# Expert tiles: the rows' transposes moved next to those of h, and the up product regrouped by part

### Which function is being tuned?

```python
logits = x @ w_gate
e_idx = np.argmax(logits, axis=1)
...
for e in range(E):                      # E = 8, D = 512, F = 1024, 1536 tokens
    mask = e_idx == e
    h = np.maximum(x[mask] @ w1[e], 0.0)
    ye = h @ w2[e]
    out[mask] = gate_w[mask, None] * eom[mask, e, None] * ye
```

### What does the change do?

On TensorE the transposes of the rows of tile i + 2 move from ahead of the down product of tile i to behind it, directly ahead of the transposes of h. The up product waits first for xe_hi alone, makes in each half the eight products with xe_hi first and the four with xe_lo last, and waits for xe_lo between them in the first half. On VectorE the remainder of the rows is taken after the weighing. The number of matmuls and transposes is the same.

```diff
@@ VectorE, tile(i)
                 relu_half(i + 1)
+                weigh(i)
                 rows_lo(i + 2)
-                weigh(i)
                 hidden_lo(i + 1)
@@ TensorE
             def up(i, slot, k):
 
-                pe.wait_ge(xe_done, i + 1)
+                pe.wait_ge(xe_hi_done, i + 1)
                 pe.sem_inc(passed_pe, 1)
                 for c in range(2):
                     pe.wait_ge(w1_split, PIECES * k + c + 1)
                     pe.sem_inc(passed_pe, 1)
                     for kd in range(KD):
-                        rows = slice(kd * P, (kd + 1) * P)
                         a = kd * FE + c * FE_HALF
-                        last = split_product(ps[:, 1 + c, :], (xe_hi[:, rows], xe_lo[:, rows]),
-                                             (w1_sb[:, 2 * slot, a:a + FE_HALF], w1_sb[:, 2 * slot + 1, a:a + FE_HALF]),
-                                             kd == 0, kd == KD - 1)
+                        for part in range(2):
+                            nc.tensor.matmul(ps[:, 1 + c, :], xe_hi[:, kd * P:(kd + 1) * P],
+                                             w1_sb[:, 2 * slot + part, a:a + FE_HALF],
+                                             start=(kd == 0 and part == 0), stop=False)
+                    if c == 0:
+                        pe.wait_ge(xe_done, i + 1)
+                        pe.sem_inc(passed_pe, 1)
+                    for kd in range(KD):
+                        a = kd * FE + c * FE_HALF
+                        last = nc.tensor.matmul(ps[:, 1 + c, :], xe_lo[:, kd * P:(kd + 1) * P],
+                                                w1_sb[:, 2 * slot, a:a + FE_HALF], start=False, stop=(kd == KD - 1))
                     last.then_inc(he_ready[c], 1)
@@ TensorE, order of the tiles
             up(1, *of_tile(1))
+            down(0, 0, 0)
             rows_transpose(2)
-            down(0, 0, 0)
             hidden_transpose(1)
             def tile(i):
                 up(i + 1, *of_tile(i + 1))
+                down(i, *of_tile(i))
                 rows_transpose(i + 2)
-                down(i, *of_tile(i))
                 hidden_transpose(i + 1)
```

### Where does the old version spend its time?

The page is one execution under the profiler, slowest core; times in us unless marked ns, Lnnn a source line. Parts: engine busy times, 40 slices in busy tenths (PEclk is TensorE's granted clock), DMA queues, the critical chain, the costliest instruction groups (busy, mean ns, idle before and its releaser), DMA issues.

```text
span 767.7 us, 11537 instructions
## 1 busy us (share of the span) xinstructions
PE 724.2 (94%) x3868; PEld 621.7 (81%) x3869; DVE 451.6 (59%) x950; ACT 336.9 (44%) x635; POOL 131.8 (17%) x145
## 2 busy tenths in 40 slices
PE   4999999999999899999999999999838999999995
PEld 4899999999999878888888888888726878888884
DVE  6999999999999745454344434333474583222221
ACT  4787878877887733333212222222223371211110
POOL 4334333443343000000000000000021211111111
PEclk9999999999999999999999999999858999999998
DMA  7455455564453120001200010000136550111111
GB/s 169 106 138 156 134 132 138 141 172 129 112 148 98 65 76 1 1 0 45 67 1 0 1 56 0 1 2 0 56 126 244 191 208 29 43 42 43 42 43 43
DMA packets 37534, 61.34 MB, mean 80 GB/s; under 512 B 5903, under 2 KB 17887, under 8 KB 37472
## 3 DMA queue, kind: packets, MB, share of 16 engines
q1 hardware_dynamic: 34832, 52.80, 23.7%
q0 software_dynamic: 2400, 7.34, 2.9%
q10 hardware_dynamic: 240, 0.39, 0.2%
HBM read 38.18 MB, written 9.96 MB: 63 GB/s over the span
## 4 chain that ended last, share of the span: by engine, by line
PE 85%; DVE 6%; DMA 3%; issue 2%; SPq 2%; ACT 1%; DVEq 0%; ACTq 0%; POOL 0%; POOLq 0%
PE ps L1210 51%; PE ps L1265 8%; PE ps L1280 7%; PE ps L1252 4%; PE ps L1253 4%; PE ps L1294 3%; PE ps L1230 2%; PE ps L1401 1%; DVE w_sb L949 1%; PE ps L1487 1%; DMA kq_lo<-kq_hi 1%; DMA w_raw<-in_moe_w 1%; DVE neg_max L708 1%; PE ps L1463 1%; PE ps L1390 1%
## 5 line engine op out<-in xcount | busy, mean ns | idle before, releaser
L1210 PE MATMUL ps<-x_parts,w_in_hi 128*128 128x512 f32 x384 | 118.4, 390 | 0.0
L785 DVE TENSOR_TENSOR g_sb<-g_sb 128x512 f32<-128x512 f32 x48 | 33.2, 692 | 142.2 <-ACT g_sb L1090 142.2
L1026 ACT ACTIVATE probs<-ps,row_bias,row_scale 128x768 f32<-128x768 f32 x96 | 95.3, 993 | 21.2 <-DVE row_bias L714 21.0
L1038 ACT ACTIVATE pt_hi<-ps 128x384 fp32r<-128x384 f32 x192 | 84.5, 491 | 32.7 <-PE ps L1265 31.0
L723 DVE TENSOR_TENSOR pt_lo<-ps,pt_hi 128x384 fp32r<-128x384 f32 x192 | 97.1, 547 | 0.8 <-ACT pt_hi L1038 0.8
L708 DVE TENSOR_REDUCE neg_max<-ps 128x1 f32<-128x768 f32 x96 | 91.4, 952 | 9.8 <-PE ps L1253 9.6
L1090 ACT ACTIVATE g_sb<-ps 128x512 f32<-128x512 f32 x48 | 28.7, 598 | 151.3 <-PE ps L1210 151.3
L1265 PE MATMUL ps<-ident,probs 128*128 128x128 f32 x576 | 83.9, 281 | 2.0 <-DVE pt_lo L723 2.0
L1210 PEld LDWEIGHTS ps<-x_parts,w_in_hi 128*128 128x128 f32 x384 | 72.0, 188 | 14.9
L1265 PEld LDWEIGHTS ps<-ident,probs 128*128 128x128 f32 x576 | 64.9, 141 | 20.6 <-issue 14.7
L1210 PE MATMUL ps<-w_out_hi,g_hi 128*128 128x512 f32 x192 | 76.8, 400 | 1.5 <-DVE g_lo L793 1.5
(11 more groups left out here) (177 smaller groups left out, 1213.1 us busy)
## 6 DMA issues: line engine op xcount, KB each, us to landing
w_raw<-in_moe_w SPq DMA_DIRECT2D x12, 1024.0 KB, 7.3
w_in_raw<-in_moe_w_in SPq DMA_DIRECT2D x16, 256.0 KB, 3.1
w_out_raw<-in_moe_w_out SPq DMA_DIRECT2D x16, 256.0 KB, 3.2
kq_raw<-in_q SPq DMA_DIRECT2D x16, 192.0 KB, 3.8
v_nat<-in_v SPq DMA_DIRECT2D x16, 192.0 KB, 3.4
x_pairs<-x_pair SPq DMA_DIRECT2D x8, 384.0 KB, 2.4
x_rows<-x_sb SPq DMA_DIRECT2D x12, 256.0 KB, 2.0
kq_raw<-in_k SPq DMA_DIRECT2D x15, 192.0 KB, 3.8
```

The lines of the kernel that those rows point to most:

```text
L785: nc.vector.tensor_tensor(g_sb[:, m, :], g_sb[:, m, :], g_sb[:, m, :], ALU.mult).then_inc(g_step, 1)
L1026: nc.scalar.activation(probs[:, m, :].rearrange("p (c n) -> p c n", c=2), banks(2 * m, 2), ACT.Exp, bias=row_bias[:, m:m + 1], scale=row_s ...
L1038: nc.scalar.activation(pt_hi[:, c, a * HT:(a + 1) * HT, x * P:(x + 1) * P], ps[:, 4 + a, 0:HALF].rearrange("p (k n) -> p k n", n=P), ACT.C ...
L1210: ins = nc.tensor.matmul(out, stationary[a], moving[b], start=first and (a, b) == passes[0], stop=last and (a, b) == passes[-1])
```

### How long did it take before?

| what | value |
|---|---|
| the profiled execution's own time | 769.57 us |
| its span | 767.7 us |
| TensorE busy | 724.2 us (94%) |
| VectorE / ScalarE busy | 451.6 us (59%) / 336.9 us (44%) |
| matmuls ps<-w_sb,xe_hi, those with xe_lo not counted | 224 |
| TensorE idle before these | 4.1 us, of it 2.9 us put down to xe_lo and 1.3 us to issue |
| stretch 630 to 755 us: TensorE busy, granted clock | 123.51 of 125.00 us, 1.00 |
| stretch 630 to 755 us: VectorE, ScalarE busy | 37.73 us, 24.19 us |
| one xe_lo operation on VectorE | 0.69 us |

### What was expected?

The prediction took TensorE as the limit in the expert stage. Eleven tiles at 0.69 - 0.08 us lose 6.7 us, less 0.7 at tile 0, plus 0.3 at the end: 6.3 us slower, 775.4 us, range 770.5 to 779.

### Did it help?

The kernel now needs 0.67% more time.

The changed kernel takes 774.14 us (median of 6 runs, 772.61 to 775.14) against 768.95 us of the kernel before (6 runs beside it): ratio 1.0067, 95% interval 1.0054 to 1.0080. It is 5.2 us slower. The profiled execution, the fastest of its six, took 772.61 us; its span is 770.8 us against 767.7 us.

A forecast was written before the change was run, and what follows sets the result against it.

The forecast's parts named there:

- When xe_hi is done, and when the product starts: Expert stage, steady tile: xe_hi done 1.24 us and the up product started 1.84 us after the rows' transposes start.
- covered by eight products: Up product: xe_lo comes later than xe_hi, but eight products with xe_hi, 1.9 us, cover it.
- The distance from a finished input to the first matmul: Ahead of the up product: 0.60 us, read at the last down product, which passes the same kind of two waits.
- the gap: Ahead of the up product: TensorE runs out of transposes at 1.15 us and stands idle about 0.69 us.
- The saved switch: Expert stage: putting both groups of transposes together removes one switch from transposes to matmuls, about 0.08 us a tile.
- The net of 0.61 us for a tile: Steady tile: gap of 0.69 us less the 0.08 us of one switch between transposes and matmuls.
- the eleven tiles: Of 14 tiles, those left without tile 0, tile 1 and the one behind 1.26 us of issue; together 6.7 us lost.
- One tile gave back: The tile behind the 1.26 us of issue was forecast to keep its waits, with no loss or gain counted.
- The earlier start of tile 0: First up product: tile 0 gains about 0.7 us, as it no longer waits for xe_lo.
- The extra work ahead of the last h_lo: End of the stage: xe_hi and xe_lo that nobody needs stand ahead of the last h_hi and h_lo, about 0.3 us.

### Why was the prediction right?

The forecast was 775.4 us (770.5 to 779); 774.14 us was measured. The main cause is the one that was named: with the rows' transposes directly ahead of those of h, the up product waits for xe_hi, the copy that ScalarE makes of these rows, and TensorE, which had no gap there before, stands still for about 0.57 us in eleven tiles. The up products of steady tiles start 13.09 us apart instead of 12.49 us. Three runs show it: with the rows' transposes put back ahead of the down product, and the regrouped product kept, a steady tile takes 12.49 us and the kernel 767.87 us; with the transposes moved and the old product, which waits for xe_lo as well, 13.82 us and 784.05 us; and with the transposes still next to each other, but of rows that are needed a tile later, the steady tile is 12.50 us again.

**When xe_hi is done, and when the product starts.** Forecast: 1.24 and 1.84 us after the rows' transposes start. Measured: 1.23 us (701.79 to 703.02) and 1.80 us (to 703.59). That xe_lo, the remainder, would be covered by eight products held too: it is done at 703.75 us and first used at 705.55 us. The distance from a finished input to the first matmul was taken from the last down product of the kernel before, which passes two waits in the same way: 0.60 us there, 0.57 us here. In the forecast 0.09 us of the gap was xe_hi coming after the last transpose. The twelve transposes take 0.44 + 0.79 us, to 703.02 us, when xe_hi is done, so the whole gap is this distance: hidden as long as xe was ready early, it is now open in each tile.

**What that distance is made of.** It is mostly not the way of the signal. With the wait for the weights, whose count comes from a register, put ahead of the wait for xe_hi, and no increment of a semaphore left behind it (there were two), it fell from 0.57 to 0.16 us, the steady tile from 13.09 to 12.69 us and the kernel to 769.29 us. So some 0.4 of the 0.6 us that a tile lost was work of TensorE's own issue that stood behind the last wait without need. The sequencer's rows of the changed kernel show the same 0.41 us: its first step behind the wait for xe_hi starts at 703.06 us, 0.04 us after xe_hi, and the register work for the first matmul at 703.47 us.

**The saved switch, which failed.** The forecast said that putting both groups of transposes together removes one switch of about 0.08 us a tile. It does not: with the groups together and no gap, a tile takes 12.50 us, not 12.41. In that kernel the four transposes of the rows take 0.43 us to the next instruction (690.84 to 691.27), where before, with a matmul behind them, they took 0.36 us and the matmuls' first pair 0.08 us more. The same 0.08 us had only been booked on the matmul. Single rows of the trace before show it: the transposes start 0.11 us apart, the matmul behind them starts 0.03 us after the last one (696.04 to 696.07) and is recorded with 0.48 us instead of 0.40. This is twelve transposes at about 0.11 us each, wherever they stand.

**Why the sum held all the same.** The transposes thus end 0.08 us later than the forecast had them and the product starts 0.04 us earlier, so the gap is 0.57 us and not 0.69, and nothing is saved beside it. The net of 0.61 us for a tile, 0.69 less 0.08, came out right (0.60 us) by luck: one misread 0.08 us stood in it twice with opposite signs. Over the eleven tiles 6.7 us were forecast, and the trace has 6.69 us (1.21 for two tiles and 5.48 for nine).

**One tile gave back.** The forecast let the tile keep its time in which TensorE had stood still for 1.26 us with nothing named. It became 0.51 us shorter (14.46 to 13.95 us). The wait there hangs on VectorE's 8.9 us of work on new weights, which follows h_hi and not the up product: before it started 2.99 us after the up product (613.11 to 616.10 us), now 2.48 us (611.00 to 613.48 us), so the gap opened ahead of it was absorbed.

**First tile and end.** The earlier start of tile 0 was forecast at 0.7 us and is 0.73 us (2.77 to 2.04 us from the rows' transposes to the first matmul). The stage up to the second up product gained 1.83 us in this trace. The other 1.10 us lie between the first two up products (9.97 against 11.07 us) and go with the clock: behind 4.2 us in which TensorE waited for the first gathered rows, 0.50, its lower level, was granted from 575 to 580 us before and 0.73 from 580 to 585 us, against 0.69 and 1.00 now. The kernel with the rows' transposes put back has the same program on TensorE up to there, and was granted 0.50 and 0.70 (11.23 us), so these 1.1 us are not shown to belong to the change. The extra work ahead of the last h_lo was forecast at 0.3 us and is 0.19 us. The stage lost 4.54 us in the trace, 5.64 us without the 1.10 us of the clock, and the medians differ by 5.2 us; the forecast had 6.3 us, and the 0.51 us that one tile gave back was not in it.

### What carries over to other kernels?

Before a producer is moved closer to its consumer, add up its whole way from the trace: its own time, the copy on the other engine, and the time from the finished input to the first instruction behind the waits; that last part was nearly as long as the copy itself here (0.57 against 0.60 us), and it is seen only where the consumer has no lead. If the lead must go, put waits that are satisfied early, with their register work and their increments, ahead of the one that ends last: here that took the loss from 5.2 to 0.3 us. A steady tile still lost 0.20 us; part of that was made good by tile 0, whose up product starts 1.80 us after the first rows' transposes instead of 2.77 us. And a switch cost read from the first instruction behind a group should be checked against the sum of group and switch before it is counted as a saving.

### What did the runs show that was not expected?

- A wait with a count from a register and two increments of a semaphore, all behind the wait that ends last, cost TensorE 0.41 us in a steady tile (0.57 to 0.16 us from the input's end to the first matmul), though that wait had long been satisfied. In TensorE's sequencer an increment held up the next step by 0.15 us and the register work by 0.11 us.
- The same steps cost nothing where the product's inputs are ready early: with the rows' transposes put back, the sequencer ran 1.8 us ahead of the first matmul, and a steady tile took 12.49 us.
- Twelve 128x128 f32 transposes took the same sum in one row as in two groups: a steady tile of 12.50 against 12.49 us.
- Where TensorE waits like this, the idle time of the matmul row (0.33 us) shows little more than half of the 0.60 us that the tile lost; the weight loads' row (0.56 us) is close to it.
